# Whole 128-token stationaries for two small products of a fused recurrence and expert kernel, and four steps reordered

## The chip, the cores and the metric

The kernel runs on one core of one Trainium2 chip. The metric is the device time of one execution in microseconds (us). Most executions of a kernel agree within 0.3%.

## What is computed

A linear recurrence over 768 steps (4 batches, 8 heads of width 48) feeds a token router with 8 experts and a three-branch layer after it. Cut to what matters:

```python
for t in range(S):
    cur = np.einsum('bhd,bhe->bhde', u[None] * kt, vt)
    y[:, :, t] = np.einsum('bhd,bhde->bhe', rt, state + cur)
    state = w[None, :, :, None] * state + np.einsum('bhd,bhe->bhde', kt, vt)
x = y as 3072 rows of 384
logits = x @ w_gate                      # 3072 x 8
# each expert takes at most 384 tokens, best logits first
out[mask] = np.maximum(x[mask] @ w1[e], 0.0) @ w2[e]
h = np.maximum(np.maximum(x @ m1, x @ m2), x @ m3)
return h @ m_out
```

## The kernel before

The program writes every engine's instructions in order by hand, with semaphores between the engines. It has two parts.

**The recurrence** is cut into 24 units of 128 tokens of one batch (`NU`). In a unit, TensorE (PE) does, in this order: `scores` (L1013: r times k, two row tiles of 64), `grow` (L1049: k times v, the 48x48 products of each head that enter the state), `dots` (L1064: the sum of r, k, u and w over the head width, one number per token and head), `gate` (L1085: the router's logits, of an earlier unit), `values` (L1025: scores times v, and from the fifth unit on r times the state blocks) and `turn` (L1077: three transposes of the result rows). All of it is fp32. The loop over `n` at L1109 issues `scores(n)`, `grow(n-1)`, `dots(n-1)`, `gate(n-3)`, `values(n-1)`, `turn(n-2)`. In the trace an fp32 matmul of these steps shows as two weight loads and two matmuls, a transpose as one of each.

`values`, `grow`, `dots` and `gate` write to column tiles: 64 stationary columns go to output partitions 0 to 63, the next 64 to 64 to 127. `dots` and `gate` cut the 128 tokens into two halves and so have 8 and 6 matmuls a unit:

```python
for half in range(2):
    ts = slice(64 * half, 64 * half + 64)
    mm = pe.matmul(bank[ts, 7, 2 * n:2 * n + 2], prod[u % 2][:, n, ts], uw[:, n, :], ...)
```

`grow` reads 64 columns of k from head h on, 48 of the head and 16 of the next, so that all 64 output partitions are written. `update` (L660, VectorE) adds all 128 partitions of that product to the state.

Beside PE, VectorE (DVE) scales r and k (`scale`, L610), masks the scores (L645), adds the two parts of y (`finish`, L636) and updates the state. GpSimd (POOL) has `products(u)` (L387), which scales k of kv (L390) and then makes prod = r times k (L394), and `dot_v` (L396), dots times v. ScalarE (ACT) copies dots, state blocks, turned rows (`rows`, L480, which also issues the store of y's rows) and logits (`logits`, L476). POOL begins with `pool.wait_ge(s_npow, 2)` (L403), a table that comes from PE and ACT.

**The experts.** Routing is a search by digits: DVE compares keys with levels (`compare`, L739), PE counts, DVE chooses the next digit. For the first expert it stands alone (L907); for each later one it is woven into the matmuls of the expert before by a table (`PLAN`, L56). `begin` (L714) makes the keys and the first comparison of a search. `lo_m(0)` to `lo_m(11)` (L653) make the low halves of the shared weights; PE waits for the first nine before the branches and for all twelve before the output product (L1245, L1264). After the first search DVE runs `lo_m(9)`, `lo_m(10)`, then `lo_w1` (low half of the first expert's w1), `turned` (low half of the gathered rows), `begin(1)`, and then the first expert.

Of the kernel before, what the change touches and what calls it, by code (L numbers as in the profile page):

```python
# [30 lines left out]
B, H, S, D = 4, 8, 768, 48  # L31
# [83 lines left out]
def build(nc, rk_d, kv_d, w_d, u_d, wg_d, w1_d, w2_d, m1_d, m2_d, m3_d, mo_d, out_d):  # L115
    ctx = ExitStack()
    with ctx:
# [228 lines left out]
        def _(pool):  # L346
# [37 lines left out]
            g.memset(need[:], float(CAP)).then_inc(s_set, 1)  # L384
            g.memset(ones[:], 1.0).then_inc(s_set, 1)

            def products(u):  # L387
                q = u % Q
                pool.wait_ge(s_in[q], 48 * (u // Q + 1))
                g.tensor_tensor(kv[q][:, 0], kv[q][:, 0], npow[:], ALU.mult).then_inc(s_knsc, 1)  # L390
                pool.wait_ge(s_scaled, u + 1)
                if u >= 2:
                    pool.wait_ge(s_dot, u - 1)
                g.tensor_tensor(prod[u % 2][:], rk[q][:, 0], rk[q][:, 1], ALU.mult).then_inc(s_prod, 1)  # L394

            def dot_v(u):  # L396
                pool.wait_ge(s_dotc, u + 1)
                if u >= 2:
                    pool.wait_ge(s_y, u - 1)
                g.tensor_tensor(dotv[u % 2][:], kv[u % Q][:, 1], dot[u % 2][:].unsqueeze(2).broadcast_to([P, H, D]),  # L400
                                ALU.mult).then_inc(s_dv, 1)

            pool.wait_ge(s_npow, 2)  # L403
            for n in range(NU + 1):
                if n < NU:
                    products(n)
                if n >= 1:
                    dot_v(n - 1)

# [63 lines left out]
        def _(act):  # L473
# [45 lines left out]
            for n in range(NU + 3):  # L519
                if 2 <= n < NU - B + 2:  # L520
                    block_state(n - 2, (n - 2) % B)
                if 1 <= n < NU + 1:
                    dots(n - 1)
                if n >= 3:
                    logits(n - 3)
                if 2 <= n < NU + 2:
                    rows(n - 2, (n - 2) % 4)
                for s_ in range(2 * (n - 18), 2 * (n - 18) + 2):
                    if 0 <= s_ < 8:
                        hi_m(*divmod(s_, 3))  # L530
# [73 lines left out]
        def _(dve):  # L604
            v = nc.vector
            order = Count(dve, s_dve)
            for q in range(3):
                v.memset(rk[q][:, 1], 0.0).then_inc(s_gapk, 1)

            def scale(u):  # L610
                q = u % Q
# [295 lines left out]
            for slot_ in sorted(PLAN):  # L907
                what, n = PLAN[slot_]
                after(phase0, 0, what, n)
                if what == "digit" and n < PASSES - 1:  # L910
                    lo_m(4 + n)
            lo_m(9)
            lo_m(10)


            def turned(e, k):
# [8 lines left out]
            def expert(e, plan, first=False):  # L925
                hi0 = e * 20 + 3
                more = bool(plan)
                if more:
                    inner = resume(e + 1, ROUTE_MARK if plan is PLAN else LAST_MARK)
                    if plan is PLAN_LAST:  # L930
                        choose(inner, E - 1, last=True)

                def routing(s_):
                    if s_ in plan:
                        after(inner, e + 1, *plan[s_])

                for f in range(KF):
                    routing(f)
                    dve.wait_ge(s_hi, hi0 + (f + 1))
                    v.scalar_tensor_tensor(out=hl[:, f, :], in0=bank[:, f % BANKS, 0:CAP], scalar=0.0,  # L940
                                           in1=hh[:, f, :].bitcast(F32), op0=ALU.max, op1=ALU.subtract).then_inc(s_lo, 1)
                    if first and f >= KF - 3:
                        lo_w2(0, f - (KF - 3))
                for m in range(KX):
                    for half in range(2):
                        s_ = KF + 2 * m + half
                        if s_ < B0_SLOT - 1:
                            routing(s_)
                        if half == 1:
                            dve.wait_ge(s_hi, hi0 + (KF + m + 1))  # L950
                            v.tensor_tensor(xl[:, m, :], bank[:, (Y0 + m) % BANKS, 0:CAP], xh[:, m, :].bitcast(F32),
                                            ALU.subtract).then_inc(s_lo, 1)
                routing(B0_SLOT - 1)
                for f in range(KG):
                    if first and f == 2:
                        lo_m(11)
                    s_ = B0_SLOT + 3 * f
                    i = B0 + 3 * f
                    routing(s_)
                    if f >= 1:  # L960
                        branch_lo(hi0, f - 1)
                    if more and f == KG - 1:
                        lo_w1(e + 1, 0)
                        lo_w1(e + 1, 1)
                    routing(s_ + 1)
                    dve.wait_ge(s_br0, e * KG + (f + 1))
                    dve.wait_ge(s_fill, e * 32 + (i + 2))
                    a = tmp_a[f % 2][:]
                    v.tensor_tensor(a, bank[:, (i + 1) % BANKS, 0:CAP], a, ALU.max).then_inc(s_max1, 1)
                    routing(s_ + 2)  # L970
                    dve.wait_ge(s_max1, e * KG + (f + 1))
                    dve.wait_ge(s_fill, e * 32 + (i + 3))
                    v.tensor_tensor(tmp_c[f % 2][:], bank[:, (i + 2) % BANKS, 0:CAP], a, ALU.max).then_inc(s_max2, 1)
                branch_lo(hi0, KG - 1)
                if more:
                    lo_w1(e + 1, 2)
                    for k in range(KX):
                        turned(e + 1, k)
                    if plan is PLAN:
                        begin(e + 2)  # L980
                    for i in range(3):
                        lo_w2(e + 1, i)
# [13 lines left out]
                lo_w1(0, k)  # L996
            for k in range(KX):
                turned(0, k)
            begin(1)
            expert(0, PLAN, first=True)  # L1000
            with dve.Fori(1, E - 2) as e:
                expert(e, PLAN)
# [5 lines left out]
        def _(pe):  # L1008
# [40 lines left out]
            def grow(u):  # L1049
# [4 lines left out]
                if u >= 2:  # L1054
                    pe.wait_ge(s_state, u - 1)
                where = 4 + 2 * (b % 2)
                flat = kv[q][:].rearrange("p two h d -> p (two h d)")
                for h in range(H):
                    n, par = h // 2, h % 2
                    mm = pe.matmul(bank[64 * par:64 * par + 64, where, n * D:(n + 1) * D], flat[:, h * D:h * D + 64],  # L1060
                                   kv[q][:, 1, h, :], start=True, stop=True, skip_group_check=True)
                mm.then_inc(s_stps, 1)

            def dots(u):  # L1064
# [3 lines left out]
                else:  # L1068
                    pe.wait_ge(s_dotc, u)
                for n in range(NP):  # L1070
                    for half in range(2):
                        ts = slice(64 * half, 64 * half + 64)
                        mm = pe.matmul(bank[ts, 7, 2 * n:2 * n + 2], prod[u % 2][:, n, ts], uw[:, n, :],  # L1073
                                       start=True, stop=True, skip_group_check=True)
                mm.then_inc(s_dot, 1)

            def turn(u):  # L1077
# [7 lines left out]
            def gate(u):  # L1085
                pe.wait_ge(s_xt, u + 1)
                if u == 0:
                    pe.wait_ge(s_const, 48)
                for k in range(KX):
                    for half in range(2):  # L1090
                        ts = slice(64 * half, 64 * half + 64)
                        mm = pe.matmul(bank[ts, TURNED(u), X:X + E], xts[u % 2][:, k, ts], wg[:, k, :], start=(k == 0),  # L1092
                                       stop=(k == KX - 1))
                mm.then_inc(s_gate, 1)

            def count_first(t0, t1):
# [230 lines left out]
```

## Time and profile before

| | |
|---|---|
| median of 3 runs | 709.92 us (709.78 to 712.36) |
| the profiled execution | 711.27 us, span 709.5 us |
| busy share of the span | PE 94%, DVE 66%, ACT 29%, POOL 24% |
| chain that ended last, by engine | PE 89%, DVE 6%, issue 2% |
| granted TensorE clock, mean | 0.971 of 2.4 GHz |
| the recurrence | to about 133 us |
| first search and gather | to about 168 us |
| eight experts | to the end |

The span is from the first to the last instruction; the profiled execution took 1.35 us more than the median. In the views below PEld are weight loads, PE are matmuls, L is a line of the kernel, and a shape such as `128*64 128x2` is rows by columns of the stationary operand and partitions by columns of the moving one.

### The profile page before, as it was taken

The page shows a single profiled execution, that of the slowest core. Times are in us where ns is not written, and L with a number is a line of the kernel's source. Part 1 is how long each engine was busy: PE and PEld are TensorE (multiplying, and loading weights), DVE is VectorE, ACT ScalarE, POOL GpSimd, SP SyncE. Part 2 cuts the span into 40 slices and gives each one's busy share as a digit, 9 for nine tenths or more (in the row PEclk, how much of TensorE's full clock was granted, in tenths as well). Part 3 has the DMA queues.
Part 4 walks back from the last instruction along what each step waited for, and adds up shares of the span by engine and source line. Part 5 has one row for each costly group of instructions (what it writes and reads, how often), then busy time and mean ns, then how long its engine had stood idle before and what let it go on. Part 6 is the DMA issues. An engine that isn't in the chain of part 4 may idle for free.

```text
span 709.5 us, 15855 instructions
## 1 busy us (share of the span) xinstructions
PE 667.0 (94%) x6159; PEld 638.6 (90%) x6159; DVE 466.7 (66%) x1177; ACT 203.8 (29%) x412; POOL 173.8 (24%) x186
## 2 busy tenths in 40 slices
PE   6989999638999999999999999999999999999995
PEld 6879988527899999999999999999999999999995
DVE  8858876787776867685867567766866682362230
ACT  3323335303214411521152134213411431152121
POOL 6968877103012101210220031012101221010001
PEclk9989999759999999999999999999999999999998
DMA  8997884014023004100410050004002224000000
GB/s 200 250 251 219 225 268 172 35 60 153 0 84 130 34 1 168 46 33 0 177 44 22 0 210 23 11 17 193 33 0 104 107 84 162 0 12 23 1 1 33
DMA packets 18048, 63.62 MB, mean 90 GB/s; under 512 B 3280, under 2 KB 7120, under 8 KB 15952
## 3 DMA queue, kind: packets, MB, share of 16 engines
q0 software_dynamic: 5376, 34.61, 13.2%
q1 hardware_dynamic: 9168, 23.61, 12.4%
q10 hardware_dynamic: 3456, 4.72, 1.9%
q8 instruction: 35, 0.57, 0.4%
q14 instruction: 13, 0.11, 0.0%
HBM read 53.49 MB, written 9.44 MB: 89 GB/s over the span
## 4 chain that ended last, share of the span: by engine, by line
PE 89%; DVE 6%; issue 2%; POOL 1%; DMA 1%; ACT 0%; POOLq 0%; SPq 0%; ACTq 0%; DVEq 0%
PE bank L1183 25%; PE bank L1185 23%; PE bank L1184 23%; PE bank L1020 4%; PE bank L1044 3%; PE bank L1038 2%; PE bank L1060 2%; PE bank L1082 2%; PE bank L1073 1%; PE bank L1092 1%; PE bank L1144 1%; PE bank L1179 1%; DVE above L754 1%; DMA xg<-x_rows,ids 1%; DVE above L749 0%
## 5 line engine op out<-in xcount | busy, mean ns | idle before, releaser
L416 POOL DMA_INDIRECT raw<-in_w,w_row x16 | 17.5, 1094 | 235.4 <-issue 130.3
L452 POOL DMA_INDIRECT out<-ot,idsc x24 | 25.9, 1080 | 192.0 <-ACT ot L581 191.1
L1183 PE MATMUL bank<-hh,w2h 128*128 128x384 f32 x192 | 66.7, 347 | 1.4 <-DVE w2l L992 1.4
L1183 PE MATMUL bank<-xh,w1h 128*128 128x384 f32 x192 | 68.0, 354 | 0.0
L1184 PE MATMUL bank<-xl,w1h 128*128 128x384 f32 x192 | 64.7, 337 | 0.0
L1185 PE MATMUL bank<-xh,w1l 128*128 128x384 f32 x192 | 64.7, 337 | 0.0
L1185 PE MATMUL bank<-hh,w2l 128*128 128x384 f32 x192 | 64.5, 336 | 0.0
L1184 PE MATMUL bank<-hl,w2h 128*128 128x384 f32 x192 | 64.5, 336 | 0.0
L923 DVE TENSOR_TENSOR hl<-tmp_c,hh 128x384 fp32r<-128x384 f32 x48 | 26.8, 558 | 56.7 <-ACT hh L566 56.7
L563 ACT ACTIVATE tmp_a<-bank 128x384 f32<-128x384 f32 x48 | 23.6, 492 | 131.9 <-PE bank L1185 131.9
L553 ACT ACTIVATE hh<-bank 128x384 fp32r<-128x384 f32 x64 | 31.5, 492 | 77.2 <-PE bank L1185 77.1
L1183 PE MATMUL bank<-xh,m0h 128*128 128x384 f32 x144 | 49.9, 346 | 0.0
L1183 PE MATMUL bank<-xh,m2h 128*128 128x384 f32 x144 | 48.8, 339 | 0.0
L1183 PE MATMUL bank<-moh,hh 128*128 128x384 f32 x144 | 48.7, 338 | 0.0
L1183 PE MATMUL bank<-xh,m1h 128*128 128x384 f32 x144 | 48.7, 338 | 0.0
L1185 PE MATMUL bank<-xh,m0l 128*128 128x384 f32 x144 | 48.4, 336 | 0.0
L1184 PE MATMUL bank<-xl,m0h 128*128 128x384 f32 x144 | 48.3, 335 | 0.0
L1185 PE MATMUL bank<-xh,m2l 128*128 128x384 f32 x144 | 48.3, 335 | 0.0
L1184 PE MATMUL bank<-xl,m2h 128*128 128x384 f32 x144 | 48.2, 335 | 0.0
L1184 PE MATMUL bank<-xl,m1h 128*128 128x384 f32 x144 | 48.2, 335 | 0.0
L1185 PE MATMUL bank<-xh,m1l 128*128 128x384 f32 x144 | 48.2, 334 | 0.0
L1185 PE MATMUL bank<-moh,hl 128*128 128x384 f32 x144 | 48.1, 334 | 0.0
(191 smaller groups left out, 1726.8 us busy)
## 6 DMA issues: line engine op xcount, KB each, us to landing
rk<-in_rk SPq DMA_DIRECT2D x48, 192.0 KB, 3.9
kv<-in_kv SPq DMA_DIRECT2D x24, 384.0 KB, 5.5
x_rows<-ysb ACTq DMA_DIRECT2D x24, 192.0 KB, 3.8
given_m<-in_m SPq DMA_DIRECT2D x3, 1152.0 KB, 12.2
given_m<-in_m_out SPq DMA_DIRECT2D x1, 1152.0 KB, 17.5
out<-ot,idsc POOLq DMA_INDIRECT x24, 2.6
xg<-x_rows,idg POOLq DMA_INDIRECT x21, 3.2
raw<-in_w,w_row POOLq DMA_INDIRECT x16, 7.9
```

The source lines that it names most:

```text
L416: g.indirect_dma_start(out=raw[i][:], out_offset=None, in_=(w1_d, w2_d)[i], in_offset=bass.IndirectOffsetOnAxis(ap=w_row[:, 0:1], axis=0), ...
L452: g.indirect_dma_start(out=out_d, out_offset=bass.IndirectOffsetOnAxis(ap=idsc[:, j:j + 1], axis=0), in_=ot[:, j, :], in_offset=None, boun ...
L553: a.activation(hh[:, f, :], bank[:, f % BANKS, 0:CAP], ACT.Relu).then_inc(s_hi, 1)
L563: a.activation(tmp_a[f % 2][:], bank[:, i % BANKS, 0:CAP], ACT.Copy).then_inc(s_br0, 1)
L923: v.tensor_tensor(hl[:, f, :], tmp_c[f % 2][:], hh[:, f, :].bitcast(F32), ALU.subtract).then_inc(s_lo, 1)
L1020: mm = pe.matmul(bank[:, par, n * P:(n + 1) * P], rk[u % Q][rows, 1, n, :], rk[u % Q][rows, 0, n, :], start=True, stop=True)
L1038: pe.matmul(bank[ts, 2 + b % 2, pair], rk[q][:, 0, n, ts], blocks[:, b, n, :, :], start=True, stop=False, skip_group_check=True)
L1044: mm = pe.matmul(bank[ts, 2 + b % 2, h * D:(h + 1) * D], att[b % 2][:, par, n, ts], kv[q][:, 1, h, :], start=first_chunk, stop=first_chunk ...
L1060: mm = pe.matmul(bank[64 * par:64 * par + 64, where, n * D:(n + 1) * D], flat[:, h * D:h * D + 64], kv[q][:, 1, h, :], start=True, stop=Tr ...
L1183: pe.matmul(out, wh_, ah, start=first, stop=False)
L1184: pe.matmul(out, wh_, al, start=False, stop=False)
L1185: return pe.matmul(out, wl_, ah, start=False, stop=last)
```

## The change

`dots` and `gate` lose their loop over halves: 4 and 3 matmuls with 128 stationary columns each. `grow` reads the 48 columns of its own head and writes 48 partitions, and DVE sets the two banks that it writes to zero once at the start. Four steps are put elsewhere: on POOL prod of unit 0 goes ahead of the wait for the table; on ACT `rows(23)` goes ahead of `logits(22)`; on DVE `begin(1)` goes ahead of `lo_w1` and `turned`, and `lo_m(9)`, `lo_m(10)` go into the branches of the first expert beside `lo_m(11)`.

```diff
-            def products(u):
+            def normal(u):
                 q = u % Q
                 pool.wait_ge(s_in[q], 48 * (u // Q + 1))
                 g.tensor_tensor(kv[q][:, 0], kv[q][:, 0], npow[:], ALU.mult).then_inc(s_knsc, 1)
+
+            def bonus(u):
+                q = u % Q
                 pool.wait_ge(s_scaled, u + 1)
...
+            bonus(0)
             pool.wait_ge(s_npow, 2)
             for n in range(NU + 1):
                 if n < NU:
-                    products(n)
+                    normal(n)
+                if 1 <= n < NU:
+                    bonus(n)
...
+                if n == NU + 1:
+                    rows(n - 2, (n - 2) % 4)
                 if n >= 3:
                     logits(n - 3)
-                if 2 <= n < NU + 2:
+                if 2 <= n < NU + 1:
                     rows(n - 2, (n - 2) % 4)
...
+            for b in (4, 6):
+                v.memset(bank[:, b, 0:NP * D], 0.0).then_inc(s_gapk, 1)
...
-            lo_m(9)
-            lo_m(10)
+            begin(1)
...
-                    if first and f == 2:
-                        lo_m(11)
+                    if first and 2 <= f < 5:
+                        lo_m(7 + f)
...
-            begin(1)
             expert(0, PLAN, first=True)
...
-                flat = kv[q][:].rearrange("p two h d -> p (two h d)")
-                    mm = pe.matmul(bank[64 * par:64 * par + 64, where, n * D:(n + 1) * D], flat[:, h * D:h * D + 64],
+                    mm = pe.matmul(bank[64 * par:64 * par + D, where, n * D:(n + 1) * D], kv[q][:, 0, h, :],
                                    kv[q][:, 1, h, :], start=True, stop=True, skip_group_check=True)
...
-                    for half in range(2):
-                        ts = slice(64 * half, 64 * half + 64)
-                        mm = pe.matmul(bank[ts, 7, 2 * n:2 * n + 2], prod[u % 2][:, n, ts], uw[:, n, :],
-                                       start=True, stop=True, skip_group_check=True)
+                    mm = pe.matmul(bank[:, 7, 2 * n:2 * n + 2], prod[u % 2][:, n, :], uw[:, n, :],
+                                   start=True, stop=True, skip_group_check=True)
...
-                    for half in range(2):
-                        ts = slice(64 * half, 64 * half + 64)
-                        mm = pe.matmul(bank[ts, TURNED(u), X:X + E], xts[u % 2][:, k, ts], wg[:, k, :], start=(k == 0),
-                                       stop=(k == KX - 1))
+                    mm = pe.matmul(bank[:, TURNED(u), X:X + E], xts[u % 2][:, k, :], wg[:, k, :], start=(k == 0),
+                                   stop=(k == KX - 1))
```

POOL's order at the start of the recurrence (kv_148, kv_149 and rk_140, rk_141 are the buffers of units 0 and 1), before:

```order
L390 TENSOR_TENSOR kv_148<-kv_148,npow 128x384
L394 TENSOR_TENSOR prod_156<-rk_140 128x512
L390 TENSOR_TENSOR kv_149<-kv_149,npow 128x384
L394 TENSOR_TENSOR prod_157<-rk_141 128x512
L400 TENSOR_TENSOR dotv_158<-kv_148,dot_168 128x384
```

The same place with the change:

```order
L397 TENSOR_TENSOR prod_156<-rk_140 128x512
L390 TENSOR_TENSOR kv_148<-kv_148,npow 128x384
L390 TENSOR_TENSOR kv_149<-kv_149,npow 128x384
L397 TENSOR_TENSOR prod_157<-rk_141 128x512
L403 TENSOR_TENSOR dotv_158<-kv_148,dot_168 128x384
```

The first prod stands ahead of the first use of the table npow; from the second unit on the order is the same.

DVE's order between the end of the first search and the first expert, before:

```order
L657 TENSOR_TENSOR mol<-given_m_123,moh 128x768 x2
L986 TENSOR_TENSOR w1l<-raw_124,w1h 128x1024 x3
L918 TENSOR_TENSOR xl<-bank,xh 128x384 x3
L718 TENSOR_REDUCE best<-logit 128x24
L719 TENSOR_TENSOR choice<-logit,best 128x192
L721 TENSOR_SCALAR open<-best 128x24
L722 TENSOR_SCALAR sign<-best 128x24
L724 TENSOR_TENSOR key<-best,sign 128x24
L725 TENSOR_SCALAR hik<-key 128x24
L749 TENSOR_TENSOR above<-key,base_66 128x384 x2
```

The same place with the change:

```order
L728 TENSOR_REDUCE best<-logit 128x24
L729 TENSOR_TENSOR choice<-logit,best 128x192
L731 TENSOR_SCALAR open<-best 128x24
L732 TENSOR_SCALAR sign<-best 128x24
L734 TENSOR_TENSOR key<-best,sign 128x24
L735 TENSOR_SCALAR hik<-key 128x24
L759 TENSOR_TENSOR above<-key,base_66 128x384 x2
L995 TENSOR_TENSOR w1l<-raw_124,w1h 128x1024 x3
L927 TENSOR_TENSOR xl<-bank,xh 128x384 x3
```

The seven steps of `begin(1)`, from best to above, stand ahead of w1l and xl, and the two mol have left this place.

ACT's order at the end of the recurrence (ysb_173 and xts_175 are unit 23's), before:

```order
L482 DMA x_rows<-ysb_172 128x384
L486 COPY xts_174<-bank 128x384
L478 COPY logit<-bank 128x8
L482 DMA x_rows<-ysb_173 128x384
L486 COPY xts_175<-bank 128x384
L478 COPY logit<-bank 128x8
```

The same place with the change:

```order
L488 DMA x_rows<-ysb_172 128x384
L492 COPY xts_174<-bank 128x384
L488 DMA x_rows<-ysb_173 128x384
L492 COPY xts_175<-bank 128x384
L484 COPY logit<-bank 128x8 x2
```

The last store of rows and the last copy of turned rows no longer stand behind the copy of unit 22's logits.

## Rows read from the trace of the kernel before

**Rows 1.** The page's first part: busy us, share of the span, instructions.
```profile
PE 667.0 (94%) x6159; PEld 638.6 (90%) x6159; DVE 466.7 (66%) x1177; ACT 203.8 (29%) x412; POOL 173.8 (24%) x186
```

**Rows 2.** The chain of waits, 74 to 80 us (start us, us, what): one unit of the recurrence.
```profile
74.60 0.47 PE bank L1082 x3
75.07 1.09 PE bank L1020 x16
76.17 0.60 PE bank L1060 x16
76.77 0.43 PE bank L1073 x16
77.20 0.35 PE bank L1092 x12
...
78.96 0.22 PE bank L1044 x8
79.18 0.48 PE bank L1082 x3
```

**Rows 3.** The timeline of weight loads, 71.4 to 72.95 us (start us, us, engine, line, what).
```profile
71.98 0.55 PEld L1073 LDWEIGHTS bank<-uw,prod 128*64 128x64 f32 x16
72.44 0.44 PEld L1092 LDWEIGHTS bank<-wg,xts 128*64 128x64 f32 x12
72.79 0.20 PEld L1038 LDWEIGHTS bank<-blocks,rk 128*64 128x64 f32 x4
```

**Rows 4.** The same view, 229.58 to 229.75 us: weight loads of the output product.
```profile
229.59 0.19 PEld L1183 LDWEIGHTS bank<-moh,hh 128*128 128x128 f32 x1
229.70 0.19 PEld L1184 LDWEIGHTS bank<-mol,hh 128*128 128x128 f32 x1
```

**Rows 5.** The same view, cut at 70.55, at 70.65 and, for transposes, at 74.6 us.
```profile
70.42 0.30 PEld L1020 LDWEIGHTS bank<-rk 64*128 64x128 f32 x4 [0.17 <-DVE rk L613]
...
70.42 0.41 PEld L1020 LDWEIGHTS bank<-rk 64*128 64x128 f32 x6 [0.17 <-DVE rk L613]
...
74.53 0.20 PEld L1082 LDWEIGHTS bank<-ident,ysb 128*128 128x128 f32 x2
```

**Rows 6.** The timeline of matmuls, 73.7 to 75.05 us: the change of tiles ahead of the transposes.
```profile
74.21 0.39 PE L1044 MATMUL bank<-kv,att 128*64 128x48 f32 x8
74.53 0.55 PE L1082 MATMUL bank<-ident,ysb 128*128 128x128 f32 x3
```

**Rows 7.** The chain of waits over the span: transposes of units, and the longest issue piece.
```profile
31.42 0.48 PE bank L1082 x3
...
34.68 2.78 issue
...
56.28 0.48 PE bank L1082 x3
...
102.08 0.47 PE bank L1082 x3
...
113.74 0.48 PE bank L1082 x3
```

**Rows 8.** Windows (window us, length, busy per engine, granted clock, DMA share, GB/s).
```profile
35.00:40.00 5.00, 2.54 (x41) 2.54 (x41) 2.79 (x6) 0.00 (x0) 4.88 (x4) 0.65 1.03 250
...
60.00:70.00 10.00, 10.00 (x250) 9.26 (x245) 8.17 (x17) 3.02 (x10) 8.85 (x7) 1.00 0.76 223
```

**Rows 9.** The timeline of all engines, 0 to 28 us: two matmul groups of the start.
```profile
17.94 0.63 PE L1073 MATMUL bank<-uw,prod 128*64 128x2 f32 x16 [0.71 <-POOL prod L394]
...
23.85 1.16 PE L1020 MATMUL bank<-rk 64*128 64x128 f32 x16 [0.66 <-DVE att L648]
```

**Rows 10.** The timeline of matmuls, 128 to 133.2 us: the last gate.
```profile
132.04 0.82 PE L1092 MATMUL bank<-wg,xts 128*64 128x8 f32 x12 [0.40 <-ACT xts L486]
```

**Rows 11.** The timeline of all engines, 157 to 187 us: the first expert's first search step.
```profile
170.37 0.34 PE L1185 MATMUL bank<-xh,w1l 128*128 128x384 f32 x1
...
171.97 0.42 PE L1183 MATMUL bank<-xh,w1h 128*128 128x384 f32 x1
```

## The prediction

> **What bounds the kernel now.** I read the page first: TensorE is busy 94% of the span and no other engine over 66% [rows 1], so what the change does to TensorE decides, unless a stage waits for something else. Then the chain of waits inside the recurrence, the only stage in which the new shapes run: from one unit's transposes (74.60) to the next (79.18) it is TensorE alone, 4.58 us a unit, with no wait in it [rows 2]. There `dots` take 0.43, `gate` 0.35, `grow` 0.60 us. In the stretch from 60 to 70 us TensorE is busy all the time at the full granted clock, 2.4 GHz, while VectorE has 8.17 and POOL 8.85 of 10 us [rows 8]. So a unit gets longer by what TensorE gets, and the others have slack. Last the timeline of weight loads, to see what a `dots` matmul waits for.
>
> **What a load costs.** `dots` begin to load at 71.98, `gate` at 72.44, the next step at 72.79 [rows 3]: 16 loads of 64 columns in 0.46 us, 12 in 0.35. That is 0.058 us for two loads, one for each column tile. Are these 0.029 a load, or 0.058 for two loads that run side by side? `scores`, also in two tiles, answer: four loads of 128 columns fill 0.30 us and six 0.41 [rows 5], so two loads of 128 columns take 0.11 together. Twice the columns, twice the time. And where one undivided stationary of 128 columns is loaded, in the output product, the next load follows 0.11 later [rows 4]. These three rows fit one reading: a load costs by its columns, about 0.9 ns each, two column tiles load at the same time, and the moving columns (2 or 8) are too few to matter. Then an undivided load of 128 columns takes what two pairs of half loads took.
>
> **The change, part by part.**
>
> *Dots and gate.* A unit has 16 + 12 loads in 14 pairs, 14 x 0.058 = 0.82 us. With the change there are 8 + 6 = 14 loads of 128 columns, one after another. No row shows an fp32 load of this width into the undivided array with few moving columns, so I bound it. From above: 0.11 [rows 4, 5]. From below: the transposes, whose second load of 128 columns comes 0.20 - 0.14 = 0.06 after the first [rows 5], one load lasting 0.14. I take 0.11, since the loads of rows 4 and of `scores` are of ordinary matmuls and the transposes are another kind. 14 x 0.111 = 1.55, so +0.74 us a unit (from below: +0.0).
>
> *Two more changes of tiles.* Now `grow`, `dots`, `gate`, `values` are all in column tiles. With the change, `dots` and `gate` stand undivided between divided steps. The row for such a change: the last eight matmuls of `values` begin at 74.21 and the transposes at 74.53 [rows 6], 0.32 later, where eight such matmuls otherwise take 0.22 [rows 2]. So 0.10 each; two of them, +0.20. With `grow` gone (units after the 20th) one is added, since `scores` to `dots` is a change already: +0.10. Bounds: 0.05 and 0.15 each, the latter if the first load is also laid open.
>
> *Narrower grow.* 48 columns in place of 64: a pair of loads takes about 0.045 in place of 0.058, 8 pairs, -0.11 us a unit (bounds 0, if a tile loads all its 64 columns, and -0.11; the streaming of 48 moving columns allows no more).
>
> So +0.83 us a unit for n = 3 to 20, 18 x 0.83 = 14.9, and +0.84 for n = 21 to 24, 3.4: **+18.3 us**. VectorE and POOL do not take this back: they have slack to hide, not time to give.
>
> *Prod of unit 0 first.* TensorE waits 0.71 for that prod and, at 23.85, 0.66 for a mask that comes late behind the same POOL chain [rows 9]. Both waits go. But in the first two rounds the new `dots` add some 0.6 to 0.8 each. These cancel: 0 (bounds -1.4 and +1.6). The two settings to zero on VectorE lie before its first table, where it waits for a load; 0, or 0.5 if that cover is short.
>
> *Rows before logits at the end.* The last `gate` waits 0.40 for turned rows [rows 10]; ACT had first waited for the gate before. That goes, -0.4. The last two gates themselves take 0.3 more each. Together +0.2.
>
> *begin(1) earlier.* The last matmul of the first f-step starts at 170.37 and takes its place of 0.17; the next expert matmul starts at 171.97 [rows 11]. Between them PE waits for `above` of `begin(1)` and counts, the latter some 0.3. With `above` ready from the time when the gather was still under way, 1.1 goes: -1.1. What covers `begin(1)` in its new place is the wait for w1 and for the gathered rows. lo_m(9) and lo_m(10) move under branch matmuls; TensorE needs them only at the output product, so 0.
>
> *Stalls.* Four "issue" pieces stand in the recurrence's chain, the longest 2.78 at 34.68 [rows 7]; the granted clock of that stretch is 0.65 of 2.4 GHz, a mixture with the lower level, 1.2 [rows 8], after TensorE had stood still. From 31.42 to 56.28 four units take 24.86 in place of 18.3, from 102.08 to 113.74 two take 11.66 in place of 9.2 [rows 7]: 9.0 us in all. TensorE waits for no semaphore there; I take it that its instructions came late, with the DMA queues full (1.03 of their share [rows 8]). With the change a unit has 28 fewer loads and matmuls of some 220 and lasts 0.83 longer, and loads are asked for more slowly. So part of this should go. Its bounds are 0 and -9.0; I take two thirds, -6. This is the least certain term.
>
> **The sum**: 18.3 + 0 + 0.2 - 1.1 - 6 = +11.4. The profiled execution took 711.27, so 722.7; the median is 1.35 lower, so **721.3 us**. With all stalls left it would be 727.3, with none 718.3. Changes of tiles at 0.05 or 0.15 each would take 2 us off or add 2; a load of 0.10 in place of 0.111 would take 3 off.
>
> **The rivals.**
>
> *A matmul costs by its number, not by its columns* (faster). Then 0.029 us is the price of one small matmul, whatever it loads, and the halving saves 14 x 0.029 = 0.41 a unit; the two changes of tiles still cost 0.20. -0.21 x 22 = -4.6, with -0.4 and -1.1 for the moves and no stall gone: -6.1, so 703.8 in the median. The place is `dots` and `gate`, and the point from which it decides is a load of 0.052 (14 loads plus 0.20, less 0.11, against 0.82). The mean of rows 3 fits it as well as the forecast; against it stand the pairs of `scores` and the load of the output product [rows 4, 5]. The Trainium skill has a rule of this kind: by TensorEngine Tiling (Array Packing), section Performance Considerations, each matmul has some 60 cycles of overhead on this chip, so that one should not take a tiling factor from a dimension that is already small. By that rule, 60 cycles at 2.4 GHz being 0.025 us, the estimate would be 0.35 us less a unit. The trace does not agree that this is what binds here, as 0.11 us for a load in rows 4 and 5 is over four times that. Chance 0.06.
>
> *The undivided fp32 load is as fast as a transpose's* (no change). Then 14 x 0.06 is what there was, and only the changes of tiles and `grow` remain, +0.09 x 22 = +2; with -0.9 for the moves and half of the 6 us of stalls gone, -1.9: 708.0. For it: the transposes are the one fp32 step in the undivided array. Against it: rows 4. Chance 0.07.
>
> *The clock falls* (much slower). `dots` and `gate` would leave the array with little to stream for 1.75 us of each 5.4 (14 x 0.111 + 0.20), where it was 0.8 of 4.6. If TensorE were granted 1.2 GHz throughout the recurrence, each of 22 units would take about twice as long, +119 us: 840. Against it: in rows 8 the clock fell only after standstill, and in the stretch of full work with the present `dots` it is 1.00. Chance 0.03.
>
> **How the numbers follow.** About 0.5% (3.5 us) is what a measurement of this kernel can tell from no change. The forecast has 0.84, of which 0.80 lies over 713.5 (slower) and 0.04 just under it (same). The first rival gives faster 0.06; the second same 0.04 and faster 0.03, as its stalls may all go; the third slower 0.03. Together faster 0.09, same 0.08, slower 0.83. The range of 713.5 to 732 takes in the stalls' bounds (718.3 to 727.3) with 4 to 5 us for the other terms on either side, and leaves out most of the rivals, about 0.16, and the forecast's own tails.
>
> **What would show it.** The chain of a unit should read about 5.4 us, `dots` 0.9 to 1.0 and `gate` 0.7 in place of 0.43 and 0.35, `grow` 0.5; loads of `dots` 0.11 apart; gaps of 0.1 on both sides of `dots` and `gate`. The issue pieces should add up to 3 us or so. The first expert's second f-step should follow the first after some 0.5 us. If the loads of `dots` stand 0.06 or less apart, the main term is wrong; if a unit is 5.4 long and the time still under 714, more than the stalls went.

## The result, and the profile after

The changed kernel takes **721.35 us** (median of 4 runs, 720.03 to 722.75), the kernel before 710.65 beside it (4 runs, 709.78 to 712.36): 1.0148 times as long, with a 95% interval of 1.0119 to 1.0177. The forecast was 721.3. The profiled execution took 720.36 with a span of 718.6; mean granted clock 0.971 of 2.4 GHz, as before. In the experiments below, one execution of e5 and one of e10, over 1.5% above the fastest of its kernel, are left out of the medians.

The page's first part of the changed kernel answers to [rows 1]:

```profile
PE 683.6 (95%) x5823; PEld 655.3 (91%) x5823; DVE 473.7 (66%) x1179; ACT 204.1 (28%) x412; POOL 175.4 (24%) x186
```

TensorE has 336 matmuls fewer and is busy 16.6 us longer. Where it is longer shows in the chain of waits of the changed kernel, 75 to 83 us, the counterpart of [rows 2] (start us, us, what; L1087 turn, L1028 scores, L1067 grow, L1078 dots, L1095 gate, L1046 the first part of values):

```profile
77.39 0.48 PE bank L1087 x3
77.87 1.09 PE bank L1028 x16
78.96 0.49 PE bank L1067 x16
79.45 0.98 PE bank L1078 x8
80.44 0.68 PE bank L1095 x6
81.11 0.32 PE bank L1046 x4
...
82.84 0.48 PE bank L1087 x3
```

From one turn to the next it is 5.45 us in place of 4.58, all of it TensorE: dots 0.98 (0.43), gate 0.68 (0.35), grow 0.49 (0.60), and the first part of values 0.32, where it is 0.21 when no undivided step stands ahead of it (e1, below). Half as many matmuls take about twice as long. The timeline of weight loads, cut off after 79.5, 79.62 and 79.73 us, shows what one costs (the row of dots in each of the three answers, as in [rows 5]):

```profile
79.38 0.30 PEld L1078 LDWEIGHTS bank<-uw,prod 128*128 128x128 f32 x2
79.38 0.41 PEld L1078 LDWEIGHTS bank<-uw,prod 128*128 128x128 f32 x3
79.38 0.52 PEld L1078 LDWEIGHTS bank<-uw,prod 128*128 128x128 f32 x4
```

Each further load of 128 columns adds 0.11 us, as in [rows 4].

Windows of the changed kernel (columns as in [rows 8]) show the stretch of the old 2.78 us standstill and the only one that is left:

```profile
35.00:40.00 5.00, 5.00 (x96) 4.58 (x95) 3.74 (x7) 1.34 (x4) 3.99 (x3) 1.00 1.03 281
...
45.00:50.00 5.00, 4.54 (x67) 4.12 (x67) 3.43 (x7) 0.60 (x3) 3.99 (x3) 0.82 1.04 283
```

From 35 to 40 us TensorE now works all the time at 2.4 GHz, where it had been busy 2.54 of 5.00. The chain has one issue piece in the recurrence, 0.46 us at 45.69; with the lower clock after it, it costs 2.05 us (two units of 6.22 and 6.73 in place of 5.45).

The start is in the timeline of matmuls, 21.5 to 24 us, the scores that stood at 23.85 before [rows 9]:

```profile
22.56 1.16 PE L1028 MATMUL bank<-rk 64*128 64x128 f32 x16
```

### The profile page after: what moved, and what is told of

Its sections match the earlier page's. It is cut to its first block, busy times and chain, and to the rows that moved or that the text cites. A ratio compares the mean times of both kernels' runs of the same rounds, so it can differ in the third digit from the quotient of the medians.

```text
span 718.6 us, 15185 instructions
## 1 busy us (share of the span) xinstructions
PE 683.6 (95%) x5823; PEld 655.3 (91%) x5823; DVE 473.7 (66%) x1179; ACT 204.1 (28%) x412; POOL 175.4 (24%) x186
## 4 chain that ended last, share of the span: by engine, by line
PE 92%; DVE 5%; issue 1%; DMA 1%; POOLq 0%; ACT 0%; POOL 0%; SPq 0%
PE bank L1186 24%; PE bank L1188 23%; PE bank L1187 23%; PE bank L1028 4%; PE bank L1078 3%; PE bank L1052 3%; PE bank L1046 2%; PE bank L1095 2%; PE bank L1087 2%; PE bank L1067 1%; PE bank L1147 1%; PE bank L1182 1%; DVE above L764 1%; DMA xg<-x_rows,ids 1%; PE bank L1169 0%
## 5 line engine op out<-in xcount | busy, mean ns | idle before, releaser
L1187 PE MATMUL bank<-mol,hh 128*128 128x384 f32 x144 | 48.2, 335 | 0.0
```

Of the source, the lines that this page charges most:

```text
L1187: pe.matmul(out, wh_, al, start=False, stop=False)
```

## The experiments

Each kernel was timed against the kernel before on the same chip. Units are counted from turn to turn. A trace is of one execution, and executions differ: the kernel before took 707.19 to 716.49 us over the 55 that stood beside these experiments. So the sizes of stalls below are those of the traced executions.

**e1: the other steps of the change alone** (the changed kernel, dots and gate back in two column tiles).

```diff
-                    mm = pe.matmul(bank[:, 7, 2 * n:2 * n + 2], prod[u % 2][:, n, :], uw[:, n, :],
+                    for half in range(2):
+                        ts = slice(64 * half, 64 * half + 64)
+                        mm = pe.matmul(bank[ts, 7, 2 * n:2 * n + 2], prod[u % 2][:, n, ts], uw[:, n, :],
...
```

> The changed kernel with dots and gate cut into two column tiles again; narrow grow and the four moves stay. If a load costs by its columns (and two tiles load side by side): dots 0.45 and gate 0.35 us again, a unit about 4.47 us, the stalls of TensorE's instructions near the 9 us of the kernel before, time about 705 us, so faster than before by the narrow grow (20 x 0.11 = 2.2), the earlier begin (1.2) and the start (1 to 2). If the whole stationaries were not what made the changed kernel slower (the moves or grow did): 715 us or more.

Measured: 707.39 us (9 runs), ratio 0.9942 (0.992 to 0.9963): **faster than both kernels**. Its chain of waits (L1080 dots, L1099 gate, L1067 grow, L1046 the first part of values):

```profile
33.16 3.30 issue
...
49.83 2.25 issue
...
75.18 0.48 PE bank L1089 x3
75.66 1.09 PE bank L1028 x16
76.75 0.49 PE bank L1067 x16
77.25 0.43 PE bank L1080 x16
77.67 0.35 PE bank L1099 x12
78.03 0.21 PE bank L1046 x4
```

A unit is 4.47 us, 0.11 under that before: the narrow grow, and nothing for the tiles. The stalls are all back. They cost some 16 us in this trace (units of up to 9.41 us), where 9.0 were lost before; but the traced execution was the slowest of the nine, 713.57 us, so the median one must have lost less. So the whole stationaries are what makes the change slow, and also what made its stalls go.

**e3: the whole stationaries alone** (the kernel before with the two loops over halves taken out).

```diff
-                    for half in range(2):
-                        ts = slice(64 * half, 64 * half + 64)
-                        mm = pe.matmul(bank[ts, 7, 2 * n:2 * n + 2], prod[u % 2][:, n, ts], uw[:, n, :],
+                    mm = pe.matmul(bank[:, 7, 2 * n:2 * n + 2], prod[u % 2][:, n, :], uw[:, n, :],
...
```

> The kernel before with dots and gate on whole stationaries and nothing else changed. Cost by columns: loads 0.112 apart, dots 0.98, gate 0.68, a unit 4.58 + 0.98 = 5.55 us, +21 us over 22 units, less some 7 of stalls: about 725 us. Cost by the number of matmuls: dots and gate about half, 705 us.

Measured: 731.05 us, ratio 1.0278 (1.0227 to 1.0329). Units are 5.56 us; its chain (L1071 dots, L1088 gate):

```profile
49.39 0.54 issue
...
78.34 0.98 PE bank L1071 x8
79.32 0.68 PE bank L1088 x6
```

The unit and the small rest of stalls came as said; the median was some 6 us over. The traced execution took 727.94, 3 over, and 2.6 of that are at the start: its first turn stands at 25.3 us, where before it is at 22.65. Its window from 19 to 23 us (columns as in [rows 8]) has a clock of 0.58, where the kernel before has no lower clock:

```profile
19.00:23.00 4.00, 4.00 (x63) 3.68 (x64) 1.98 (x3) 0.86 (x3) 4.00 (x4) 0.58 1.01 236
```

What put two of the other executions at 734.2 us no trace shows.

**e4: four tiles of 32 columns** (the kernel before; the loops over halves become loops over quarters). A price by number would make this slow, a price by columns fast.

```diff
-                    for half in range(2):
-                        ts = slice(64 * half, 64 * half + 64)
+                    for half in range(4):
+                        ts = slice(32 * half, 32 * half + 32)
...
```

> The kernel before with dots and gate cut into four column tiles of 32 tokens each: twice the matmuls, half the columns in each. Cost by columns, with four tiles loading side by side: four loads in 0.03 us, dots 0.26 and gate 0.19 (from 0.43 and 0.35), but two changes of tile width at 0.10 each if these count as a change: a unit 4.4 us, time 704 to 708. If only two tiles load side by side: dots and gate as before, 4.6 to 4.8 us a unit, 710 to 715. Cost by the number of matmuls, 0.029 a load: 56 loads take 1.6 us, a unit 5.4, time 728 or more.

Measured: 721.53 us, ratio 1.0148 (1.0111 to 1.0186). Its weight loads of one unit (L1073 dots, L1092 gate), and then issue pieces of its chain:

```profile
52.87 0.35 PEld L1073 LDWEIGHTS bank<-uw,prod 128*32 128x32 f32 x32
53.12 0.52 PEld L1092 LDWEIGHTS bank<-wg,xts 128*32 128x32 f32 x24
```

```profile
25.90 2.59 issue
...
34.16 4.12 issue
...
108.65 2.27 issue
```

Two things at once. The loads answer the first rival: 32 of them take 0.35 us, 0.011 each, and those of gate begin 0.25 after the first, so four tiles load side by side and neither loads nor matmuls have a price by number near the 0.029 us of that rival. An undisturbed unit is 4.48 us, 0.10 less. But the time is 10 us worse, because stalls grew from 9 to some 21 us, and none of the three forecasts has that. TensorE ran through more instructions in the same time and ran out of them more often.

**e5: the data loads later** (the kernel before; from unit 8 on a load is asked for two units later). If full DMA queues delay TensorE's instructions, the early stalls should go.

```diff
-                    sp.wait_ge(s_yps, u - Q + 1)
+                    sp.wait_ge(s_yps, u - Q + 3)
...
```

> The kernel before, except that the loads of units 8 to 23 are asked for two units later, so that fewer of them stand in the queues at a time. If the stalls (9 us, the longest 2.8 at 34.7 us) come from TensorE's instructions waiting behind queued loads: under 3 us of stalls, no stretch of lower clock in the recurrence, time about 704. If they come from the pace at which TensorE uses up its instructions (so that the longer unit of the changed kernel cured them): stalls of 7 to 10 us as they are, time about 710.

Measured: 714.96 us (11 runs), ratio 1.0037 (1.0011 to 1.0063), in neither of the two forecasts. The early stalls went: units of 4.58, 4.75 and 5.02 stand where 8.84, 5.98 and 5.46 stood. But the shared weights are asked for behind these loads. The waits of ScalarE, 95 to 120 us, and of TensorE there (engine, line, releaser: us, times, longest):

```profile
ACT m0h L501 <- DMA given_m<-in_m: 7.8, 1, 7.8
```

```profile
PE bank L1082 <- ACT logit L478: 6.9, 1, 6.9
```

ScalarE's copy of the logits is queued behind its wait for the weights, and TensorE waits for that copy. The gain was given back, and more.

**e6 and e13: dots and gate beside the transposes.** The transposes also use the whole array, so with gate and dots between values and turn a unit has three changes of tiles in place of five. Of the changed kernel; in e13 ScalarE also copies the logits ahead of the dots:

```diff
-                    dots(n - 1)
-                if n == NU:
                     values(n - 1)
...
                 if n >= 3:
                     gate(n - 3)
+                if 1 <= n < NU + 1:
+                    dots(n - 1)
...
-                if 1 <= n < NU:
-                    values(n - 1)
                 if 2 <= n < NU + 1:
                     turn(n - 2)
```

> The changed kernel with TensorE's order in a unit scores, grow, values, gate, dots, transposes, so that the three undivided steps stand together: three changes of tiles a unit in place of five. If each change costs 0.10 us and lays the next load open: a unit 5.20 to 5.25 us in place of 5.45, 22 units, 4 to 5 us less than the changed kernel, about 717. If a change of tiles costs nothing beside the loads: 5.45 us a unit and 721.

> The run e6 (dots and gate beside the transposes), with ScalarE copying logits ahead of dots, so that the transposes no longer wait 0.40 us a unit for that copy. If it was this standstill together with the small matmuls that lowered the clock: full clock through the recurrence, a unit of about 5.3 us, 717 to 719. If the undivided steps standing together lower it by themselves: units of 5.4 and of 6.9 to 7.3 us in turn again, 745 or more.

Measured: e6 753.08 us, ratio 1.0589 (1.0557 to 1.062). e13 722.86, ratio 1.0146 (1.0089 to 1.0203). TensorE's waits in e6, 25 to 135 us:

```profile
PE bank L1087 <- ACT logit L484: 6.6, 16, 0.4
```

One window of e6 and the same of e13 (columns as in [rows 8]):

```profile
60.00:100.00 40.00, 37.52 (x572) 34.24 (x568) 20.68 (x44) 8.47 (x30) 17.55 (x18) 0.83 0.48 138
```

```profile
60.00:100.00 40.00, 40.00 (x749) 37.30 (x750) 26.93 (x60) 11.94 (x40) 23.67 (x24) 1.00 0.66 189
```

In e6 the transposes wait 0.4 us in every unit for the copy of the logits, which share their bank, and the clock falls to 1.2 GHz again and again; that costs far more than the 6.6 us of waiting (units of 7.3 and 5.8 us). Without the wait, in e13, the clock stays at 2.4 GHz and a unit is 5.22 us: 0.23 less than in the changed kernel, as two changes of tiles are gone. Its chain, one unit:

```profile
79.95 0.77 PE bank L1095 x6
80.71 0.89 PE bank L1078 x8
81.60 0.39 PE bank L1087 x3
```

Its time is no better than that of the changed kernel all the same: two units took 8.02 and 5.73 after an issue piece of 0.89 us, and the way from the last turn to the first gather is 1.1 us longer. The third rival (the clock falls) is thus real; here it came with a standstill beside the small matmuls.

**e9 and e10: loads asked for more evenly.** Loads of units 8 to 12 two units later and of 13 to 15 one later, the four shared weights one per unit, and their high halves on ScalarE a unit later; in e9 on e1, in e10 on the changed kernel.

```diff
-                    sp.wait_ge(s_yps, u - Q + 1)
+                    late = 1 + (2 if u < 13 else 1 if u < 16 else 0)
+                    sp.wait_ge(s_yps, u - Q + late)
...
```

> The changed kernel with dots and gate in column tiles again, and with loads asked for less early: units 8 to 12 two units later, 13 to 15 one unit later, the four shared weights one after another a unit apart, their high halves on ScalarE one unit later. If TensorE's late instructions stand behind queued loads: under 3 us of stalls in place of 9 to 16, a unit 4.47 us, time 696 to 701, faster than both kernels. If the stalls come from the pace alone: 705 to 708 as without the pacing.

> The changed kernel with the same later loads as the run before (e9), dots and gate on whole stationaries. Few stalls were left in the changed kernel (2 us), so 719 to 721. Against e9, where the stalls are gone too, the difference is the price of the whole stationaries alone: by loads that cost by their columns and two more changes of tiles 22 x 0.98 = 21 us; if most of the changed kernel's loss lay elsewhere, under 12.

Measured: e9 709.76 us (12 runs), ratio 0.9982 (0.9958 to 1.0006); e10 723.99 (3 runs), ratio 1.0159 (1.0108 to 1.0211). Both missed their forecasts, and as e9 kept stalls, their difference of 14.2 us does not price the whole stationaries. In e9 stalls of 1.5, 2.9 and 1.6 us stayed, at other places. The order of SP's queue in e9 tells why (issues of kv loads, 50 to 54 us):

```profile
50.05 0.43 SPq L315 DMA_DIRECT2D kv<-in_kv  x1
...
51.46 0.43 SPq L315 DMA_DIRECT2D kv<-in_kv  x1
...
53.47 0.42 SPq L315 DMA_DIRECT2D kv<-in_kv  x1
```

Where the rule steps back by a unit, two units' loads become due at once (units 12 and 13, 15 and 16): three kv loads within 3.5 us here, and two more 1.4 us apart from 57.94. The bursts were moved, not removed, and TensorE stood still from 64.11 to 67.01. In e10 no stall for instructions is left in the recurrence, but its clock fell to 1.2 GHz for 10 us, though TensorE had been busy without a gap for 8.6 us before (windows of e10, columns as in [rows 8]):

```profile
24.00:32.60 8.60, 8.60 (x150) 7.84 (x148) 8.60 (x18) 2.13 (x8) 8.60 (x7) 1.00 0.90 245
32.70:42.80 10.10, 10.10 (x101) 9.34 (x103) 4.01 (x9) 1.85 (x6) 5.08 (x5) 0.50 0.67 175
```

In the changed kernel TensorE is busy all of both stretches too, and the clock is 1.00 in both.

**e11: prod of unit 0 in its old place** (the changed kernel with POOL's old order).

```diff
-            bonus(0)
             pool.wait_ge(s_npow, 2)
...
-                if 1 <= n < NU:
+                if n < NU:
                     bonus(n)
```

> The changed kernel with POOL's order of the kernel before (prod of unit 0 behind the table). If that move hides what the whole stationaries add at the start: the first transposes at 25 us in place of 22, time 2 to 3.5 us over the changed kernel, 723.5 to 725. If the start waits for loads of data in any case: no change, 721.

Measured: 723.04 us, ratio 1.0184 (1.015 to 1.0218), 1.7 over the changed kernel's median, near the forecast. But the first transposes stand at 22.97, not at 25 (22.09 in the changed kernel). Its chain at the start:

```profile
22.51 1.21 DVE att L657 x2
23.85 1.16 PE bank L1027 x16
```

These scores start at 23.85, exactly where they start in the kernel before [rows 9], although two dots of 0.98 in place of 0.43 come ahead of them. The chain comes from POOL by way of VectorE, and the longer dots hide under it. In the changed kernel TensorE alone leads there, and the same scores start at 22.56.

**e12: more instructions on TensorE** (the changed kernel, with waits that are already met in dots and gate; 66 records a unit in the trace, two waits in each).

```diff
                 for k in range(KX):
+                    for _ in range(22):
+                        pe.wait_ge(s_prod, u + 1)
...
```

> The changed kernel with 66 more instructions a unit for TensorE's sequencer (waits that are already met, between the matmuls of dots and gate), so that a unit has about as many instructions per microsecond as in the kernel before, some 50, with the same loads and the same data traffic. If the stalls come from the pace at which instructions are used up: stalls of 7 us or more in place of 2, on top of what the waits take themselves, and a time of 727 or more. If the stalls only went with the slower demand for data: 2 us of stalls as in the changed kernel; units that stay at 5.45 to 5.6 us, 721 to 725.

Measured: 906.2 us, ratio 1.2714. It decides nothing: a met wait is not free here. Its records start 0.106 us apart in the trace, a unit is 13.6 us long, and the clock is a mixture with 1.2 GHz throughout (0.65 from 60 to 100 us). It was meant to spend instructions without spending time.

**What the traces say of the stalls.** The list of DMA queues marks two, q8 and q14, as instruction queues; the packets of q8 are of 16 KB. I counted TensorE's records (weight loads, matmuls, and the waits in its queue) in order of time and set the standstills beside those packets:

| kernel | stands still from | records before | packet of q8 | goes on |
|---|---|---|---|---|
| before | 34.68 | 961 = 193 + 3 x 256 | 34.83 to 36.07 | 37.46 |
| before | 50.42 | 1473 = 193 + 5 x 256 | 48.57 to 49.62 | 51.09 |
| before | 103.64 | 4033 = 193 + 15 x 256 | 102.14 to 103.12 | 104.55 |
| before | 109.93 | 4289 = 193 + 16 x 256 | 108.47 to 109.56 | 111.00 |
| after | 45.71 | 1217 = 193 + 4 x 256 | 43.49 to 44.75 | 46.14 |
| e1 | 33.16 | 961 | 33.72 to 34.97 | 36.46 |
| e4 | 34.16 | 961 | 35.73 to 36.91 | 38.28 |
| e9 | 64.11 | 2241 = 193 + 8 x 256 | 64.19 to 65.50 | 67.01 |

In before, after and e1, e3, e4, e9, e11, e13 and e14 there are 28 standstills of over 0.3 us, from 24 to 128 us, in which TensorE waits for no semaphore. In all 28 the number of records is 193 plus a multiple of 256, and all end 1.2 to 1.7 us after the end of a 16 KB packet. So TensorE reads its instructions in blocks of 256, and a standstill is a block that came late. When does it come? In the kernel before the block that began at 29.58 lasted to 34.68, and the packet for the next started only at 34.83. Between 67 and 92 us, packets start 0.5 to 2.0 us after a block begins, and nothing stands still. What lies ahead of the late one is shown by the DMA view of the kernel before: the kv loads that SP issues from 26 to 34 us (count, KB each, median us to landing), and the queues from 29.6 to 34.7 and from 34.7 to 36.2 us (packets, MB, share of 16 engines):

```profile
kv<-in_kv SPq DMA_DIRECT2D x5, 384.0 KB, 9.8
```

```profile
q1 hardware_dynamic: 410, 1.19, 99.0%
q10 hardware_dynamic: 94, 0.12, 6.9%
...
q1 hardware_dynamic: 94, 0.26, 92.1%
q8 instruction: 1, 0.02, 5.2%
```

Five units' loads, 768 KB each with their rk, are asked for between 25.4 and 34.1 us, and for five microseconds no packet of q8 gets through. In the changed kernel the packet is almost as late (the block begins at 31.16, the packet starts at 35.48), but its unit has fewer instructions and is longer, a block lasts 7.1 us, and the next comes just in time at 38.26. That is how the change hides most of the stalls.

**e14: no bursts** (e1; loads from unit 8 on two units later to the end, those of units 6 and 7 only after the values of units 0 and 1, the shared weights as twelve pieces of 384 KB of which two are under way, their high halves on ScalarE a unit later).

```diff
+                    if u >= 6:
+                        sp.wait_ge(s_yps, u - 5)
...
-                    sp.wait_ge(s_yps, u - Q + 1)
...
+                    sp.wait_ge(s_yps, u - Q + 3)
...
-            for n in range(4):
-                load_shared(n)
+            for j in range(12):
+                load_shared(j)
```

> This is the kernel of e1 with the loads of data asked for without bursts: those of unit 8 and later when a unit two later than now has been done, by the same rule to the end (in e9 the rule stepped back at units 13 and 16, and three units were asked for within 3.5 us, twice), and the four shared weights as twelve pieces of 384 KB, of which two are under way at a time. Theory: TensorE reads its instructions in blocks of 256, and its stalls stand at the first instruction of a block; the 16 KB packet that brings a block is asked for when the block before it begins, stands behind the data loads asked for by then, and the stall is what this takes beyond the time that a block of instructions lasts (about 4.9 us with two column tiles). In the kernel before, 3.8 MB were asked for from 26.2 to 33.7 us and the packet for the block after 34.68 came 5.2 us late. Without bursts the packets should start within 2.5 us of the beginning of a block from 35 us on, no issue piece over 0.6 us should stand between 35 and 95 us, and at most 1 us about the shared weights; units of 4.47 us, no window from 35 to 95 us under a clock of 1.00; the time 697 to 701 us. Rival: the pace of TensorE's instructions makes them late whatever the loads do; then stalls of 10 us and more stay, and the time is 705 to 712. Second rival, as in e5: ScalarE waits for the shared weights, which come later; then 702 to 712 with the lost time after 100 us and no stall before.

Measured: **705.01 us** (6 runs), ratio 0.9925 (0.9901 to 0.995), the lowest median of all. SP's kv loads in e14, and its window from 60 to 95 us:

```profile
45.97 0.42 SPq L315 DMA_DIRECT2D kv<-in_kv  x1
...
50.80 0.43 SPq L315 DMA_DIRECT2D kv<-in_kv  x1
...
54.68 1.22 SPq L315 DMA_DIRECT2D kv<-in_kv  x1
```

```profile
60.00:95.00 35.00, 35.00 (x880) 32.38 (x876) 28.59 (x64) 11.33 (x39) 31.46 (x24) 1.00 0.76 222
```

From 36.5 to 111 us packets start 0.2 to 2.3 us after a block begins, and no standstill for instructions is left to the end of the recurrence: the theory held. The time does not decide it, as it lies 4 us over the forecast and in the ranges of both rivals; the first rival's stalls of 10 us and more did not stay. Pieces of 0.72 and 0.70 us are left at 28.15 and 35.81, with the lower clock after them (units of 8.59 and 5.56, 5.2 us over), and 1.7 us at the shared weights, where ScalarE still waits. The early ones stand in the first fill, in which VectorE scales unit 4 at 22.97 and its data landed at 22.9: there loads can hardly be put off, which no run tries. Against e1 the gain lies within the two intervals; that the stalls from 36.5 us on are gone is seen in the trace.

## Why the prediction was right, point by point

In the profiled executions the change costs 720.36 - 711.27 = 9.1 us, where 11.4 were forecast; the medians differ by 10.7. That the median came within 0.05 us of the 721.3 is luck: the traced execution of the kernel before lies 0.6 over its median and that of the changed kernel 1.0 under its own, and in the parts errors of +0.4 and +0.2 stand against four of -0.2 to -1.3. By parts:

| part | forecast | measured | from |
|---|---|---|---|
| longer units | +18.3 | +18.7 | from the scores of the next row to the last turn, without stalls |
| start | 0 | -1.3 | scores at 22.56, not 23.85 |
| stalls | -6 | -7.0 | 9.0 before, 2.05 after |
| end of the recurrence | +0.2 | 0.0 | last turn to first gather |
| begin(1) | -1.1 | -1.5 | first gather to first w2 |
| the experts after that | 0 | +0.2 | first w2 to the end |

**The load: right.** 0.11 us for an undivided load of 128 columns, where rows bounded it by 0.06 and 0.11. The choice of the ordinary matmul's row over the transpose's decided it. That two tiles load side by side was read from three rows; e4 showed the same for four tiles.

**The first rival falls.** 0.98 and 0.68 us for half as many matmuls is no price by number, and e4's 0.011 us is under any such price. The Trainium skill's rule in TensorEngine Tiling (Array Packing), section Performance Considerations, some 60 cycles of overhead a matmul, by estimate 0.025 us at 2.4 GHz, would make e4's 32 records of dots 0.8 us; the row has 0.35, so the trace does not agree for tiles side by side. The second rival (a load as fast as a transpose's) falls by the same rows as the load.

**Changes of tiles: right.** The eight loads of dots at 0.111 make 0.89, and the step has 0.98: 0.09 for the change into it. Behind gate, the first part of values has 0.32 for 0.21: 0.11. Forecast: 0.10 each. e13, where two of the five are gone and a unit is 0.23 shorter, confirms the size.

**Narrow grow: right.** 0.49 for 0.60, alone in e1's unit too.

**The start failed**, by 1.3 us. The step was: both waits go, "But in the first two rounds the new `dots` add some 0.6 to 0.8 each. These cancel". They don't, since the longer dots lie under POOL's chain, as e11 shows: with POOL's old order the scores start at 23.85 with either dots; with the new order they start at 22.56 with the long ones and at 22.47 with the short (e1). So moving prod is worth its 1.3 us nearly in full. The same rows would have told it: TensorE waited there [rows 9], and what is put ahead of a wait costs nothing until the wait is used up.

**The end** came to 0.0 where +0.2 was forecast. The last two gates, in the timeline of matmuls:

```profile
141.06 0.83 PE L1095 MATMUL bank<-wg,xts 128*128 128x8 f32 x6 [0.24 <-ACT xts L492]
...
142.44 0.83 PE L1095 MATMUL bank<-wg,xts 128*128 128x8 f32 x6
```

The wait of 0.40 ahead of the last gate [rows 10] went, as forecast. "The last two gates themselves take 0.3 more each" held for one of them: the last but one took 0.83 in place of 0.52, the last 0.83 in place of 0.82. In the kernel before, the last gate ran after its wait at a granted clock of 0.54 (132 to 133 us), a mixture with 1.2 GHz; in the changed kernel the clock from 142 to 143 us is 1.00. A wait of 0.24 for turned rows now stands ahead of the last gate but one, where it was under 0.1.

**begin(1): right in kind.** From the start of the last matmul of the first f-step to that of the first of the second it was 1.60 us [rows 11]. In the timeline of all engines after, 168 to 194 us, it is 0.34:

```profile
180.51 0.34 PE L1188 MATMUL bank<-xh,w1l 128*128 128x384 f32 x1
...
180.85 0.43 PE L1186 MATMUL bank<-xh,w1h 128*128 128x384 f32 x1
```

So 1.26 at the named place, and 1.5 over the whole stretch; the other 0.3 lies between the first gather and the first matmul with w1 (7.90 us, 8.17 before).

**Stalls: right in kind, and near in size.** That instructions came late behind full DMA queues was taken as likely and called the least certain term; the 16 KB packets and e14 now show it. That "a unit has 28 fewer loads and matmuls of some 220 and lasts 0.83 longer" was the right reason: the block of 256 ahead of the late packet lasts 7.1 in place of 5.1 us. That "loads are asked for more slowly" plays no great part, as the packet still started 4.3 us into its block (5.2 before). The third rival did not come about in the changed kernel, whose clock is 0.971 as before; e6 and e10 show that it was nearer than a chance of 0.03 says. The argument against it, that the clock fell only after standstill, does not hold in e10.

So the change is slower for one reason, the undivided steps (their loads and the two changes of tiles), and by these traces it would be slower still by 7 us if it did not hide late instructions. Its other steps alone (e1) gain 0.6%.

## What to carry to other kernels

Where the stationary is wide and the moving side is a few columns, price a matmul by the columns that it loads: on TensorE, splitting it into tiles that load side by side costs little, merging tiles costs the full width. But finer tiles are more instructions, and in e4 these came too late (10 us slower). An issue piece in TensorE's chain while the DMA engines are full is worth a look at the instruction queue: count the records to see whether such pieces stand multiples of 256 apart, and spread the loads rather than the work. A slower stage can hide such a stall, so take the stalls of a stage apart before its gain or loss is put down to the instructions changed.

## What the runs showed of the hardware

- TensorE's instructions arrive in blocks of 256, by 16 KB packets that queue with data loads; TensorE went on 1.2 to 1.7 us after the packet's end in 28 of 28 cases. The block ahead of the first late packet lasted 7.1 us in the changed kernel and 5.1 before, blocks without a standstill in e4 4.3 to 4.7; so the finer the tiles, the less delay is hidden.
- Tiles of 32 columns load four side by side: 32 fp32 records in 0.35 us. An undivided fp32 load of 128 columns takes 0.11 us, a pair of 64 columns 0.058, and a change between divided and undivided use some 0.1.
- A record of met waits took 0.106 us in TensorE's queue (e12).
- The clock fell to 1.2 GHz in e10 (0.50 from 32.7 to 42.8 us) with TensorE busy for 8.6 us ahead of it, and in e6 (0.83 from 60 to 100 us) with a standstill of 0.4 us a unit, while e13 and the changed kernel, with the same matmuls, mostly kept 2.4 GHz. What decides between them stays open.
